# Attention inputs as two contiguous transfers per group; state rows kept as the last supertile and stored by batch

### What is the reference?

```python
# x (8, 8, 512, 64), state (8, 8, 32, 64), float32
scores = scale * x @ state.T ;  a = softmax(scores);   xread = a @ state
scores2 = scale * state @ x.T;  a2 = softmax(scores2); sread = a2 @ x
x = concatenate([xread, sread], axis=2)       # -> (4608, 512) rows
# mixture of experts: N, D, E, F = 4608, 512, 8, 1024
logits = (x / norm(x)) @ (emb / norm(emb)).T / tau
expert_idx = argmax(logits); gate_w = softmax(logits)[expert_idx]
out[mask] = gate_w[mask] * (relu(x[mask] @ w1[e]) @ w2[e])   # for each expert e
# dense MLP, d_ff 2048
h = x @ w_in
g = h * clip(h + 3, 0, 6) / 6
return g @ w_out
```

### Which lines change?

The host lays the inputs of a group out in two arrays: `x_scores` holds for each partition the two `xT` rows and the `stT` row (1152 floats), `x_reads` the four `xtok` rows and the `bd` row (1154 floats). One transfer each takes the place of two, and the semaphores count 16 for a group instead of 32. The 256 state rows (tiles `XTILES` to `TILES`) stay out of the sorted list: they form the last supertile in their own order, by a copy of `token_words`. So `by_expert` has only the 32 tiles of tokens, the rank product gets eight more columns with the counts over those 32 tiles, and the first supertile's gather reaches over 13 tiles of slots instead of 11. The last supertile's results leave by eight direct stores of 32 rows, one for each batch, four from SyncE and four from ScalarE, instead of two indirect ones from GpSimd. The hunk that declares the two new semaphores is left out here.

```diff
@@ -68,11 +68,11 @@
         eng.wait_ge(sem, value)
 
 
-def program(nc, xT_in, x_in, st_in, stT_in, embT_in, tau_in, w1_in, w2_in, win_in, wout_in, out):
+def program(nc, xs_in, xv_in, embT_in, tau_in, w1_in, w2_in, win_in, wout_in, out):
     x_rows = nc.dram_tensor("x_rows", [TILES * P, DM], F32, kind="Internal").ap()
     x_slots = nc.dram_tensor("x_slots", [SLOT_TILES * P, DM], F32, kind="Internal").ap()
     y_slots = nc.dram_tensor("y_slots", [SLOT_TILES * P, DM], F32, kind="Internal").ap()
-    by_expert = nc.dram_tensor("by_expert", [TILES * P, 3], I32, kind="Internal").ap()
+    by_expert = nc.dram_tensor("by_expert", [XTILES * P, 3], I32, kind="Internal").ap()
 
     with ExitStack() as ctx:
         def sb(name, shape, dt=F32):
@@ -91,7 +91,7 @@
         ones_bf = sb("ones_bf", [P, P], BF16)
         before_bf = sb("before_bf", [P, P], BF16)
         chunk_rows = 3
-        counts_mask = sb("counts_mask", [P, chunk_rows, TILES + 1, E], BF16)
+        counts_mask = sb("counts_mask", [P, chunk_rows, TILES + 2, E], BF16)
         logits = sb("logits", [P, TILES, E])
         sumsq = sb("sumsq", [P, TILES, QUADS])
         token_words = sb("token_words", [P, TILES, 3], I32)
@@ -124,10 +124,12 @@
 
 
         a = Area()
-        xT = [a(2, S) for _ in range(2)]
-        stT = [a(2, PAIR // 2) for _ in range(2)]
-        xtok = [a(TPB, QC) for _ in range(2)]
-        bd = [a(QW) for _ in range(2)]
+        for_scores = [a(2 * S + PAIR) for _ in range(2)]
+        xT = [v[:, 0:2 * S].rearrange("p (k s) -> p k s", k=2) for v in for_scores]
+        stT = [v[:, 2 * S:].rearrange("p (k s) -> p k s", k=2) for v in for_scores]
+        for_reads = [a(TPB * QC + QW) for _ in range(2)]
+        xtok = [v[:, 0:TPB * QC].rearrange("p (t c) -> p t c", t=TPB) for v in for_reads]
+        bd = [v[:, TPB * QC:] for v in for_reads]
         st_sb = a(S)
         row_e = a(TPB * HQ, NS)
         col_e = a(S)
@@ -276,7 +279,6 @@
 
         x_rows_b = x_rows[0:XTILES * P, :].rearrange("(b t p) c -> b p t c", t=TPB, p=P)
         s_rows_b = x_rows[XTILES * P:TILES * P, :].rearrange("(b s) (h d) -> b h s d", s=NS, d=D)
-        x_in_b = x_in.rearrange("b (t p) c -> b p t c", p=P)
 
         block = ctx.enter_context(nc.Block())
@@ -307,17 +309,14 @@
             def load_scores(b, q, ahead=0):
 
                 wait_count(sp, pe_se, 2 * b + (2 * ahead + q - 1))
-                src = xT_in[ahead:][bass.ds(b, 1), 2 * q:2 * q + 2].rearrange("a k p s -> (a p) k s")
-                sp.dma_start(xT[q], src).then_inc(a_loaded[q], 16)
-                sp.dma_start(stT[q], stT_in[ahead:][bass.ds(b, 1), q:q + 1].rearrange("a c p k s -> (a c p) k s"))\
+                sp.dma_start(for_scores[q], xs_in[ahead:][bass.ds(b, 1), q:q + 1].rearrange("a c p n -> (a c p) n"))\
                   .then_inc(a_loaded[q], 16)
 
             def load_values(b, q, ahead=0):
 
                 wait_count(sp, pe_sr, 2 * b + (2 * ahead + q - 1))
-                sp.dma_start(xtok[q], x_in_b[ahead:][bass.ds(b, 1), :, :, q * QC:(q + 1) * QC].rearrange("a p t c -> (a p) t c"))\
-                  .then_inc(b_loaded[q], 16)
-                sp.dma_start(bd[q][:, 0:QO], st_in[ahead:][bass.ds(b, 1), q:q + 1].rearrange("a c p n -> (a c p) n"))\
+                sp.dma_start(for_reads[q][:, 0:TPB * QC + QO],
+                             xv_in[ahead:][bass.ds(b, 1), q:q + 1].rearrange("a c p n -> (a c p) n"))\
                   .then_inc(b_loaded[q], 16)
 
             def store_x(b, q, ahead=0):
@@ -386,6 +385,15 @@
                     sp.wait_ge(w_ready, n_set * CHUNKS + c + 1 - (RING if n_set > 2 or c >= RING else c + 1))
                     load_raw(sp, n_set, c, raw_ring[c % RING], raw_loaded[c % RING])
 
+            def store_last(t):
+
+                sp.wait_ge((res_act, res_dve)[t % 2], 2 * B + t // 2 + 1)
+                for b in range(4 * t, 4 * t + 4):
+                    sp.dma_start(out[b * (S + NS) + S:(b + 1) * (S + NS), :], res[t][b % 4 * NS:(b % 4 + 1) * NS, :])                      .then_inc(out_last, 16)
+
+            store_last(0)
+            sp.wait_ge(out_last, 16 * B)
+
         @block.gpsimd
         def _(pool):
             pool.memset(ident[:], 0.0).then_inc(consts, 1)
@@ -414,17 +422,16 @@
                       allow_small_or_imprecise_dtypes=True).then_inc(consts, 1)
             pool.iota(out_row[:, 0:XTILES].rearrange("p (b t) -> p b t", t=TPB), [[S + NS, B], [P, TPB]], base=0,
                       channel_multiplier=1).then_inc(rows_made, 1)
-            for i in range(P // NS):
-                pool.wait_ge(rows_made, 1 + i)
-                pool.iota(out_row[i * NS:(i + 1) * NS, XTILES:TILES], [[P // NS * (S + NS), TILES - XTILES]],
-                          base=S + i * (S + NS), channel_multiplier=1).then_inc(rows_made, 1)
-            pool.wait_ge(rows_made, 1 + P // NS)
+            pool.iota(out_row[:, XTILES:TILES], [[0, TILES - XTILES]], base=0, channel_multiplier=0).then_inc(rows_made, 1)
+            pool.wait_ge(rows_made, 2)
             pool.wait_ge(mask_filled, chunk_rows)
             for c in range(chunk_rows):
 
-                pool.affine_select(out=counts_mask[:, c], in_=counts_mask[:, c], compare_op=ALU.is_gt,
+                pool.affine_select(out=counts_mask[:, c, 0:TILES + 1], in_=counts_mask[:, c, 0:TILES + 1], compare_op=ALU.is_gt,
                                    fill=0.0, base=-P * c, pattern=[[E, TILES + 1], [1, E]],
                                    channel_multiplier=-1).then_inc(consts, 1)
+                pool.wait_ge(consts, 12 + c)
+                pool.tensor_copy(counts_mask[:, c, TILES + 1], counts_mask[:, c, XTILES]).then_inc(x_mask_made, 1)
 
             def lo_part(slot, c, whole):
@@ -498,17 +505,18 @@
                 gather_x(j)
 
             pool.wait_ge(tokens_sorted, 1)
-            for t in range(TILES):
+            pool.dma_start(sorted_words[:, XTILES:], token_words[:, XTILES:]).then_inc(words_in, 16)
+            for t in range(XTILES):
                 pool.indirect_dma_start(by_expert, bass.IndirectOffsetOnAxis(ap=sorted_at[:, t:t + 1], axis=0),
                                         token_words[:, t], None).then_inc(words_stored, 16)
-            pool.wait_ge(words_stored, 16 * TILES)
-            pool.dma_start(sorted_words[:], by_expert.rearrange("(t p) c -> p t c", p=P)).then_inc(words_in, 16)
+            pool.wait_ge(words_stored, 16 * XTILES)
+            pool.dma_start(sorted_words[:, 0:XTILES], by_expert.rearrange("(t p) c -> p t c", p=P)).then_inc(words_in, 16)
             pool.wait_ge(tables_made, 2)
             for n_set in range(2, E):
                 end = pool.value_load(last_tile[0:1, n_set - 2:n_set - 1], min_val=0, max_val=SLOT_TILES)
                 split_set(n_set, n_set % 2, end)
             end = pool.value_load(last_tile[0:1, E - 2:E - 1], min_val=0, max_val=SLOT_TILES)
-            reach = TPB + E - 1
+            reach = TPB + TILES - XTILES + E - 1
 
             def gather_y(s, tiles):
                 for t in range(tiles):
@@ -523,7 +531,7 @@
                     pool.indirect_dma_start(out, bass.IndirectOffsetOnAxis(ap=sorted_words[:, 4 * s + t, 1:2], axis=0),
                                             res[t], None).then_inc(out_stored[t], 16)
 
-            pool.wait_ge(words_in, 16)
+            pool.wait_ge(words_in, 32)
             for i in range(4):
                 pool.wait_ge(slots_stored[i], 16 * len([j for j in range(2, SLOT_TILES) if j % 4 == i]))
             for i in range(2):
@@ -543,16 +551,15 @@
                 if s + 2 <= B:
                     pool.wait_ge(pe_ty, 2 * (s + 1))
                     gather_y(s + 2, TPB if s + 2 < B else TILES - XTILES)
-            store_out(B, TILES - XTILES)
             for t in range(TPB):
-                pool.wait_ge(out_stored[t], 16 * (B + (1 if t < TILES - XTILES else 0)))
+                pool.wait_ge(out_stored[t], 16 * B)
 
         @block.tensor
         def _(pe):
 
             def scores(b, q):
                 g = 2 * b + q
-                pe.wait_ge(a_loaded[q], 32 * b + 32)
+                pe.wait_ge(a_loaded[q], 16 * b + 16)
                 wait_count(pe, st_copied, g)
                 for p in range(2):
                     mm = pe.matmul(PS[two_heads(p), 0, :], stT[q][:, p], xT[q][:, p], start=True, stop=True)
@@ -592,7 +599,7 @@
 
             def row_reads(b, q):
                 g = 2 * b + q
-                pe.wait_ge(b_loaded[q], 32 * b + 32)
+                pe.wait_ge(b_loaded[q], 16 * b + 16)
                 pe.wait_ge(e1t_copied, g + 1)
                 wait_count(pe, xr_read, g)
                 for t in range(TPB):
@@ -664,12 +671,12 @@
                 mm = pe.matmul(PS[0:n, c, 0:P], oh[:, c * P:c * P + n], ones_bf[:], start=True, stop=True)
             mm.then_inc(tile_counts, 1)
             pe.wait_ge(tile_counts_sb, chunk_rows)
-            pe.wait_ge(consts, 11 + chunk_rows)
+            pe.wait_ge(x_mask_made, chunk_rows)
```

(21 more changed lines are left out.)

### Where does the old version spend its time?

How to read it: one execution, slowest core, us unless ns; L and a number is a source line. 1 busy time by engine, 2 the same in 40 slices (tenths; PEclk the granted TensorE clock), 3 DMA queues, 4 the chain that set the end, 5 groups by cost and what they waited for, 6 DMA issues and landing times. The chain is left out here.

```text
span 1393.0 us, 20554 instructions
## 1 busy us (share of the span) xinstructions
PE 1329.5 (95%) x6719; PEld 1093.4 (78%) x6720; DVE 545.0 (39%) x990; ACT 302.2 (22%) x627; POOL 424.4 (30%) x348
## 2 busy tenths in 40 slices
PE   6883999999999999979999999999999999999996
PEld 4662788888888888867888888888888888888885
DVE  6885222212222212245444444443444344443343
ACT  5772212212212212231111111111111111111121
POOL 3330774666883436766020020200201002010010
PEclk9995999999999999979999999999999999999999
DMA  7991768724553233441010010100101001000000
GB/s 246 344 314 33 230 224 280 215 58 151 175 187 128 103 101 133 147 159 67 0 61 0 1 60 0 60 0 0 60 0 40 20 0 60 0 23 23 1 31 16
DMA packets 72926, 130.59 MB, mean 94 GB/s; under 512 B 11488, under 2 KB 32032, under 8 KB 72896
## 3 DMA queue, kind: packets, MB, share of 16 engines
q1 hardware_dynamic: 49168, 72.14, 15.5%
q0 software_dynamic: 12208, 37.08, 8.4%
q10 hardware_dynamic: 11520, 20.98, 4.8%
HBM read 91.25 MB, written 38.85 MB: 93 GB/s over the span
## 5 line engine op out<-in xcount | busy, mean ns | idle before, releaser
L841 PE MATMUL PS<-weights,operands 128*128 128x512 f32 x1632 | 395.9, 390 | 1.5 <-DVE work L1329 1.3
L831 PE MATMUL PS<-operands,weights 128*128 128x512 f32 (+1 forms) x1728 | 394.5, 378 | 0.0
L831 PEld LDWEIGHTS PS<-operands,weights 128*128 128x128 f32 x1728 | 314.2, 189 | 61.4
L841 PEld LDWEIGHTS PS<-weights,operands 128*128 128x128 f32 x1632 | 304.0, 188 | 64.1 <-DVE work L1329 1.7
L523 POOL DMA_INDIRECT out<-work,sorted_words x34 | 33.4, 983 | 667.3 <-ACT work L1049 659.6
L1043 ACT ACTIVATE operands<-work 128x512 fp32r<-128x512 f32 (+1 forms) x144 | 87.7, 609 | 589.2 <-DVE work L1329 589.2
L1327 DVE TENSOR_SCALAR work<-PS 128x512 f32<-128x512 f32 (+1 forms) x144 | 95.3, 662 | 306.2 <-PE PS L831 306.2
L708 PE MATMUL PS<-weights,operands 128*128 x888 | 212.3, 395 | 1.1 <-DVE operands L1289 1.1
L739 PE MATMUL PS<-weights,operands 128*128 x888 | 212.1, 394 | 0.8 <-DVE operands L1300 0.8
L708 PEld LDWEIGHTS PS<-weights,operands 128*128 128x128 f32 x888 | 164.0, 188 | 34.8 <-issue 1.3
L739 PEld LDWEIGHTS PS<-weights,operands 128*128 128x128 f32 x888 | 164.0, 188 | 34.4 <-issue 1.1
(11 more groups left out here) (163 smaller groups left out, 800.0 us busy)
## 6 DMA issues: line engine op xcount, KB each, us to landing
raw_weights<-in_w SPq DMA_DIRECT2D x24, 512.0 KB, 3.3
work<-in_w SPq DMA_DIRECT2D x24, 512.0 KB, 3.8
y_slots<-work ACTq DMA_DIRECT2D x41, 256.0 KB, 2.3
x_slots<-work SPq DMA_DIRECT2D x39, 256.0 KB, 3.6
work<-x_slots ACTq DMA_DIRECT2D x39, 256.0 KB, 3.0
work<-in_xT SPq DMA_DIRECT2D x16, 512.0 KB, 4.1
work<-in_x SPq DMA_DIRECT2D x16, 512.0 KB, 4.8
raw_weights<-in_w POOLq DMA_DIRECT2D x16, 512.0 KB, 4.7
```

The lines of the kernel that those rows point to most:

```text
L831: mm = pe.matmul(PS[:, up_bank(s, f), 0:n], W[:, c0:c0 + P], y[k][:, 0:n], start=(k == 0 and y is yTh and w == W1H), stop=(k == KD - 1 and ...
L841: return pe.matmul(PS[:, 4 + t, :], g[f % 2][:, t * P:(t + 1) * P], W[:, c0:c0 + DM], start=(f == 0 and g is gh and w == W2H), stop=(f == ...
```

### How fast was the old version?

| | |
|---|---|
| median of 3 runs | 1397.82 us (1395.82 to 1398.53) |
| the profiled execution | 1394.78 us |
| its span | 1393.0 us |
| TensorE busy | 1329.5 us, 95% |
| VectorE, ScalarE, GpSimd busy | 39%, 22%, 30% |
| mean granted TensorE clock | 0.98 |
| DMA packets, moved | 72926, 130.59 MB |

### Faster or slower?

The edit saved 0.54% of the run time.

The changed kernel takes 1390.01 us (1387.70 to 1391.14), the kernel before 1397.48 us: ratio 0.9946, 95% interval 0.9935 to 0.9956, 7.5 us less. The profiled execution took 1389.86 us, its span is 1388.1 us. The time lies where it was forecast; the two traces do not put the gain where it was forecast.

A forecast was written before the change was run, and what follows sets the result against it. Attention was taken to be held by its transfers, with all 16 DMA engines busy. 1397.8 us less 6.5 us for fewer packets, with 0 for the tail, gave 1391.3 us, range 1386.5 to 1396.5.

The forecast's parts named there:

- The tail: End of the kernel: direct stores issue their last near 1384.4 us and land it about as late; 0 within 0.7 us.
- Fewer packets: Attention's loads: 768 packets fewer per group save 0.43 us in each of 15 intervals, 6.5 us in all.
- The estimate of 11 ns: Attention's DMA packets: a straight line through two queues' packet times gives 0.039 ns per byte plus 11 ns per packet.
- The way to the other side: Attention: 4.6 KB packets delay row stores, VectorE waits longer, 0.25 us x 16 lost, 1402 us; slower by over 0.2%: 0.07.
- The side terms: Two scatters fewer on GpSimd and eight more rank product columns: off the path or costing tenths of a us.

### Why the time was right and the reasons were not

The main cause of the 7.5 us is the end of the kernel: GpSimd, which made the last two stores before, takes 6.1 to 6.7 us to end after the result or landing that it waits for last, and in the changed kernel it has its last wait over 40 us before the end, so that this time is hidden. With the new tail and the old loads the kernel took 1391.12 us beside 1396.35, ratio 0.9959; with the old tail and the new loads 1395.75, ratio 0.999. With both halves of the change, and GpSimd only made to wait for the stores of the other two engines, the span ended 9.4 us after VectorE's last result instead of 3.7 (1396.7 us, one execution). That the time came out where it was forecast is luck: a term put at 6.5 us that is worth about 1, and a term put at 0 that is worth 5 to 6, nearly cancel.

- **The tail was forecast as worth 0 within 0.7 us. It is worth 5.2 us by those medians, 3.9 to 7.5 us by the interval of the ratio.** This is a step that failed. It compared the landing of the last stores and took it to be about as late after as before, and that half was sound: the last landing is 3.9 us after VectorE's last result before (1384.12 + 2.7 against 1382.9) and 3.3 us after it in the changed kernel (1385.8 + 1.9 against 1384.4). What it left out stood on the page: the span went on to 1393.0 us, 6.2 us past the last landing. A forecast that stops at the last transfer assumes that this remainder is the same for every kernel. It is not. Counted from the last byte moved, it is 6.6 us before, 6.3 us when GpSimd waits for the stores of the other two queues and moves nothing itself, 7.0 us when it issues them as direct stores, and 0.8 us when GpSimd is out of it. With a wait for VectorE's last result alone, GpSimd still ended 6.1 us behind that result.

The kernel before from 1382 to 1393 us in 40 slices of 0.275 us, last byte by 1386.4:

```profile
DMA  0000000049900896000000000000000000000000
```

The changed kernel from 1383 to 1388.1 us in 40 slices of 0.13 us, last byte by 1387.3, with its last issues and their landing:

```profile
DMA  0000000000000007929979698699994761000000
...
out<-work ACTq DMA_DIRECT2D x4, 64.0 KB, 1.9
...
L1075 ACTq DMA_DIRECT2D out<-work x4: 377/448/497, 1384.4 to 1385.8; - x4
```

- **Fewer packets were forecast to save 0.43 us a group, 6.5 us in all. They save about 1 us: 0.6 us by the medians of the kernel with the new loads alone, 0 to 2.8 us by the interval of its ratio, 0.998 to 1.0.** This step failed too. The packets did get fewer, 24708 to 13999 between 20 and 100 us, and the DMA engines' time in packets fell from 100.7% to 95.4%. But the bytes did not move faster, 322 GB/s after against 329 before, and the groups did not come closer: they ran over 85.9 to 89.2 us in the five traces with the new loads (the changed kernel and four variants of it) and over 85.7 and 86.9 us in the two with the old ones. That the DMA engines were busy all the time was read rightly; that time taken from them would shorten the groups was not. With 262 KB less per group and as many packets, the groups ran over 80.4 us instead of 87.8. The Trainium skill, DMA: Bandwidth & Descriptors, Specifications, gives about 358 GB/s as the limit of the memory per core. The means between 20 and 100 us, 318 to 329 GB/s in the seven traces of kernels that load all bytes, lie below it, but stretches of 2 us in the changed kernel reach 396 GB/s, above it; so the measurement decides, and that figure does not show what the limit is here.

- **The estimate of 11 ns that each packet costs beside its bytes was only half borne out.** It came from a straight line through the packets of two queues that differ in more than size: one is SyncE's, which mixes loads and stores, the other GpSimd's, which only loads weights. On the main queue 12987 packets of 1698 B took 80.7 ns each (0.819 x 16 x 80 us / 12987), where the line gives 77 and bytes alone, at the 47.9 ns for 954 B of before, would give 85. And the packets of the weight queue, unchanged at 3641 B, went from 152 to 171 ns (0.135 x 16 x 80 us / 1008); they took 152 ns in both traces with the old loads and 157 to 171 ns in the five with the new. So a packet's time depends on what else the engines move, and the line's intercept is no fixed cost that goes with the packet.

- **What the new loads do instead.** One landing now covers all of a group's read inputs. The columns are size and the median from issue to landing in us; the first line is of the kernel before between 20 and 100 us, and TensorE waited for that transfer:

```profile
work<-in_state SPq DMA_DIRECT2D x14, 65.0 KB, 5.2
```

and of the changed kernel in the same stretch:

```profile
work<-in_x_reads SPq DMA_DIRECT2D x14, 577.0 KB, 6.7
```

The waits for it became fewer and longer: between 20 and 100 us seven to nine in each of the five traces with the new loads, the longest 2.2 to 3.3 us, ten and eleven of at most 1.8 us in the two with the old ones. Their sums, 9.0 to 11.3 against 9.1 and 10.7 us, do not differ clearly. Behind some of the long ones TensorE's clock fell. Two stretches of the changed kernel by 2 us (behind the five engines stand the granted clock, the busy share of the DMA engines and GB/s):

```profile
50.00:52.00 2.00, 0.82 (x8) 0.58 (x6) 1.86 (x8) 1.74 (x6) 0.00 (x0) 1.00 1.03 366
52.00:54.00 2.00, 1.49 (x16) 1.49 (x16) 0.49 (x1) 1.42 (x5) 0.00 (x0) 0.75 1.08 344
54.00:56.00 2.00, 2.00 (x8) 0.57 (x8) 1.43 (x4) 0.00 (x0) 1.30 (x2) 0.50 0.91 339
...
86.00:88.00 2.00, 1.08 (x10) 0.84 (x8) 1.90 (x9) 1.61 (x6) 0.00 (x0) 1.00 1.03 378
88.00:90.00 2.00, 0.77 (x12) 0.77 (x14) 0.71 (x2) 1.67 (x6) 0.00 (x0) 1.00 0.99 280
90.00:92.00 2.00, 2.00 (x13) 0.75 (x12) 1.31 (x4) 0.00 (x0) 1.19 (x2) 0.64 1.01 396
92.00:94.00 2.00, 2.00 (x16) 1.52 (x14) 1.88 (x9) 0.37 (x1) 1.91 (x2) 0.51 0.96 302
```

After 0.82 busy us in 2, and again after 1.08 and 0.77, the granted clock goes from 1.00 to 0.50, which is 1.2 instead of 2.4 GHz, and comes back some 3 us later. TensorE had waited for this transfer, 1.7 us up to 52.5 and 2.2 us up to 89.2. All five traces with the new loads and all bytes show at least one such fall between 16 and 102 us, behind waits of 1.7 to 3.3 us; the two with the old loads show 1.00 there throughout, with waits of up to 1.8 us, and so does the one with fewer bytes, whose longest wait for the transfer is 1.3 us. The length of one wait does not decide it: the changed kernel waited 2.0 us up to 29.3 and the clock stayed at 1.00. The Trainium skill, TensorE: Matmul & The Clock Gate, Part 1, says that a hardware block gates the clock by how busy the engine has been of late; these rows agree. So part of what the new loads may have gained goes into the clock. How much was not isolated; as an estimate from these rows, about 3 us at half clock cost TensorE at most half of that, 1.5 us each time.

- **The way to the other side, row stores landing later behind large packets and VectorE waiting for its row buffer, did not come.** The row stores did land a little later, by the medians 4.6 us instead of 4.4 for those of 512 KB and 4.4 instead of 3.7 for those of 8 KB. But VectorE waited 5.8 us in all for its row buffer before and has no such wait in the changed kernel between 20 and 100 us; there it waits for TensorE instead, 9.6 us where it was 1.4.

- **The side terms, put off the path or at tenths of a microsecond, show nothing clear of the scatter.** Two scatters fewer and eight more columns in the rank product lie between attention and the end, and from the last group to VectorE's last result it took 1278.4 us before and 1277.7 us after, within the 1276.5 to 1279.6 us of all traces.

Open stays what GpSimd does in its 6 us; the traces show no instruction of it there. Open is also what limits attention: the clock alone does not, for with the clock at 1.00 throughout and all bytes the groups ran over 85.7 and 86.9 us, and with 262 KB less over 80.4; but the rate of all bytes and the landing of the one transfer that TensorE waits for were not told apart.

### What carries over to other kernels?

Forecast the end of a kernel to the end of the span, and look first at which engine has the last wait: if the span goes on for microseconds after the last transfer, ask which engine ends late, and move its last work to another or let it finish early. Where the DMA engines are busy all the time, compare GB/s before counting packets: here merging transfers with rows of 0.5 to 2 KB at 329 GB/s left the rate and the time nearly as they were, and taking bytes away shortened the time. One landing in place of two can turn short waits into a long one, and TensorE's clock may fall for that.

### What did the runs show of the hardware that was not expected?

- GpSimd ends 6.1 to 6.7 us after what it waits for last: 6.1 us after an engine's result, 6.1 us after the landing of other engines' stores, 6.2 to 6.7 us after that of its own. With SyncE and ScalarE as the last the span ends 0.4 us after the last landing, 0.8 us after the last byte.
- Between 20 and 100 us nearly the same bytes in 43% fewer packets moved at 322 GB/s instead of 329, and the unchanged packets of the weight queue took 171 ns instead of 152.
- After waits of 1.7 and 2.2 us in TensorE its clock stood at half for some 3 us; after another of 2.0 us, and after waits of up to 1.8 us in the kernels with the old loads, it did not fall.
